# A gate split between VectorE and ScalarE, an earlier weight load, and state decays on ScalarE

**Trace summary.** One profiled execution on the slowest core, in us unless ns is written; L12 is line 12 of the kernel. 1 busy time (PEld: TensorE's weight loads), 2 busy tenths in 40 slices (PEclk: granted clock), 3 DMA queues, 4 the chain that ended last, 5 costly groups with the idle time before them and its releaser, 6 DMA issues.

```text
span 882.3 us, 16059 instructions
## 1 busy us (share of the span) xinstructions
PE 870.9 (99%) x6528; PEld 712.3 (81%) x6528; DVE 607.5 (69%) x993; ACT 415.4 (47%) x739; POOL 0.8 (0%) x10
## 2 busy tenths in 40 slices
PE   9899999999999999999999999999999999999997
PEld 8677788888888888878888888888888888888886
DVE  8899987777777777745677865655656556565563
ACT  5555544344444434433455644544544544544543
POOL 0000000000000000000000000000000000000000
PEclk9999999999999999999999999999999999999999
DMA  6754332225123221201443301001001002000001
GB/s 189 217 171 147 120 114 77 63 65 180 42 77 113 78 77 51 109 2 36 152 170 102 150 0 72 36 1 72 36 1 72 36 0 72 36 1 0 36 1 39
DMA packets 31343, 66.53 MB, mean 75 GB/s; under 512 B 3232, under 2 KB 18080, under 8 KB 29728
## 3 DMA queue, kind: packets, MB, share of 16 engines
q1 hardware_dynamic: 30992, 65.39, 22.6%
q10 hardware_dynamic: 272, 0.05, 0.0%
HBM read 47.35 MB, written 18.09 MB: 74 GB/s over the span
## 4 chain that ended last, share of the span: by engine, by line
PE 95%; DVE 2%; DMA 1%; issue 1%; ACT 0%; SPq 0%; ACTq 0%; DVEq 0%
PE ps L547 45%; PE ps L510 43%; PE ps L351 2%; PE ps L440 2%; PE ps L392 1%; PE ps L425 1%; DMA w_raw<-w 1%; DVE dec_sb L300 1%; PE ps L247 0%; DVE dec_sb L313 0%; DMA raw_sb<-raw 0%; PE ps L403 0%; DVE kx_sb L309 0%; DVE g_hl L578 0%; DVE h_sb L562 0%
## 5 line engine op out<-in xcount | busy, mean ns | idle before, releaser
L547 PE MATMUL ps<-g_hl,w_hl 128*128 128x512 f32 x1728 | 428.6, 392 | 0.0
L510 PE MATMUL ps<-x_hl,w_hl 128*128 128x512 f32 x1728 | 423.6, 389 | 4.2 <-ACT a_sb L558 4.0
L510 PEld LDWEIGHTS ps<-x_hl,w_hl 128*128 128x128 f32 x1728 | 323.9, 188 | 73.5 <-issue 4.5
L547 PEld LDWEIGHTS ps<-g_hl,w_hl 128*128 128x128 f32 x1728 | 321.1, 188 | 70.5 <-DVE g_hl L578 0.4
L574 ACT ACTIVATE g_hl<-g_sb 128x512 fp32r<-128x512 f32 x192 | 120.5, 628 | 154.3 <-DVE g_sb L567 150.0
L578 DVE TENSOR_TENSOR g_hl<-g_sb,g_hl 128x512 fp32r<-128x512 f32 x192 | 131.9, 687 | 58.5 <-ACT g_hl L574 58.4
L591 DVE TENSOR_SCALAR a_sb<-h_sb 128x512 f32<-128x512 f32 x96 | 40.9, 426 | 140.1 <-ACT h_sb L585 140.1
L585 ACT ACTIVATE h_sb<-ps,bias 128x512 f32<-128x512 f32 x96 | 66.1, 688 | 120.6 <-PE ps L510 120.6
L599 ACT ACTIVATE h_sb<-a_sb 128x512 f32<-128x512 f32 x96 | 60.7, 632 | 66.3 <-DVE a_sb L594 66.3
L558 ACT ACTIVATE a_sb<-ps,bias 128x512 f32<-128x512 f32 x96 | 65.8, 686 | 42.9 <-PE ps L510 42.4
L562 DVE SCALAR_TENSOR_TENSOR h_sb<-a_sb 128x512 f32<-128x512 f32 x96 | 65.8, 686 | 21.5 <-ACT a_sb L558 21.5
(11 more groups left out here) (68 smaller groups left out, 303.5 us busy)
## 6 DMA issues: line engine op xcount, KB each, us to landing
w_raw<-w SPq DMA_DIRECT2D x32, 384.0 KB, 3.6
raw_sb<-raw SPq DMA_DIRECT2D x22, 448.0 KB, 4.5
x_dram<-o_hl SPq DMA_DIRECT2D x6, 1536.0 KB, 5.9
x_hl<-x_dram SPq DMA_DIRECT2D x6, 1536.0 KB, 6.4
raw_sb<-raw SPq DMA_DIRECT2D x22, 228.4 KB, 3.2
v_sb<-v_in SPq DMA_DIRECT2D x24, 192.0 KB, 3.4
out<-o_hl SPq DMA_DIRECT2D x17, 256.0 KB, 2.1
x_dram<-y_sb SPq DMA_DIRECT2D x40, 96.0 KB, 2.1
```

The lines of the kernel that those rows point to most:

```text
L510: mm = pe.matmul(ps[:, bank, :], w_hl[:, j, a, k * P:(k + 1) * P], x_hl[:, slot, c, k, :], start=k == 0 and i == 0, stop=k == KT - 1 and i ...
L547: mm = pe.matmul(ps[:, O_BANK + k, :], w_hl[:, j, a, DM + k * P:DM + (k + 1) * P], g_hl[:, m % 3, c, :], start=j == 0 and i == 0, stop=j = ...
```

**Starting point.**

| | before |
|---|---|
| time, median of 3 | 885.47 us (884.46 to 885.57) |
| the profiled execution, its own time | 884.09 us |
| its span | 882.3 us |
| TensorE busy (matmul) | 870.9 us, 99% |
| VectorE busy | 607.5 us, 69% |
| ScalarE busy | 415.4 us, 47% |
| VectorE, 40 to 70 us | 9.76, 9.79, 9.90 of each 10 us |
| granted TensorE clock | 1.00 |

**Computes.**

```python
for t in range(S):                                   # B=4, H=8, S=768, D=48
    state = alpha[:, :, t, :, None] * state + einsum('bhd,bhe->bhde', k[:, :, t], v[:, :, t])
    y[:, :, t] = einsum('bhd,bhde->bhe', q[:, :, t], state)
x = y.transpose(0, 2, 1, 3).reshape(B * S, H * D)
h = x @ w_in                                         # first layer, beta = 1
x = where(h >= 1, h, where(h <= -1, 0, (h + 1) ** 2 / 4)) @ w_out
h = x @ w_in2                                        # second layer
out = (h * cos(h)) @ w_out2
```

**Patch.** In the first 16 steps the gate is `dve_bound` (the minimum with 0.5) on VectorE, `act_square` on ScalarE and `dve_larger` on VectorE, with VectorE's split of a weight moved between its two operations; the later steps keep `dve_gate`. The second hidden block goes to a spare PSUM bank. Weight 3 is loaded ahead of raw 5. From the fifth chunk on the decays of the states are four ScalarE operations with a factor per row in place of one VectorE operation.

```diff
+SPARE_BANK = O_BANK + 2
...
-        def dve_decay(dve, g, c):
-            m = g % 2
-            t = t_sb[:, m, :, c][:, :, None].broadcast_to([ROWS, PAIRS, D])
-            dve.tensor_tensor(u_sb[:, m, c, :, :], st_sb[:, 1 - c, :, :], t, ALU.mult).then_inc(sem[f"u{c}"], 1)
+        def act_decay(act, g, c):
+            for p in range(PAIRS):
+                i = act.activation(u_sb[:, g % 2, c, p, :], st_sb[:, 1 - c, p, :], ACT.Copy, scale=t_sb[:, g % 2, p, c:c + 1])
+            i.then_inc(sem[f"u{c}"], 1)
+
+        def act_within(act, g):
+            act.wait_ge(sem["s0"], states_added(g))
+            act.wait_ge(sem["tt"], g + 1)
+            act_decay(act, g, 1)
+
+        def act_next(act, g):
+            if g < CHUNKS and not head_of_batch(g):
+                act.wait_ge(sem["s1"], states_carried(g - 1))
+                act.wait_ge(sem["tt"], g + 1)
+                if g >= 2:
+                    act.wait_ge(sem["y"], g - 1)
+                act_decay(act, g, 0)
...
-            dve.wait_ge(sem["s0"], states_added(g))
-            dve.wait_ge(sem["tt"], g + 1)
-            dve_decay(dve, g, 1)
+
+        def dve_carry(dve, g):
+            m = g % 2
             if not end_of_batch(g):
                 dve.wait_ge(sem["u1"], g + 1)
                 dve.tensor_tensor(st_sb[:, 1, :, :], kv_bank(g, 1), u_sb[:, m, 1, :, :], ALU.add).then_inc(sem["s1"], 1)
...
+        def hidden_bank(m):
+            return SPARE_BANK if m == 1 else H_BANK
...
-                if m >= 1:
-                    pe.wait_ge(s["ar"], m)
+                if m == 1 and s is sem:
+                    pe.wait_ge(s["u0"], decayed(FIRST))
+                elif m >= 2:
+                    pe.wait_ge(s["ar"], 1 if m == 2 else m)
...
-                pe_hidden(pe, j, t % 2, H_BANK, x_lo).then_inc(s["h"], 1)
+                pe_hidden(pe, j, t % 2, hidden_bank(m), x_lo).then_inc(s["h"], 1)
...
+            if m == 0:
+                pe.wait_ge(s["ar"], 2)
             pe.wait_ge(s["gl"], m + 1)
...
+        def dve_bound(dve, s, m):
+            dve.wait_ge(s["ar"], m + 1)
+            dve.tensor_scalar(h_sb[:, m % 2, :], a_sb[:, m % 2, :], 0.5, None, ALU.min).then_inc(s["ss"], 1)
+
+        def act_square(act, s, m):
+            act.wait_ge(s["ss"], m + 1)
+            act.activation(h_sb[:, m % 2, :], h_sb[:, m % 2, :], ACT.Square).then_inc(s["sq"], 1)
+
+        def dve_larger(dve, s, m):
+            dve.wait_ge(s["sq"], m + 1)
+            if m >= 2:
+                dve.wait_ge(s["gh"], m - 1)
+            dve.scalar_tensor_tensor(g_sb[:, m % 2, :], a_sb[:, m % 2, :], 0.25, h_sb[:, m % 2, :], ALU.subtract, ALU.max)\
+                .then_inc(s["gm"], 1)
...
                     act_w_hi(act, s, FT + m - (STEPS - FT + 3))
+                if m < FT:
+                    act_square(act, s, m)
                 if later is not None and m < FT:
                     later(act, m)
...
-                dve_gate(dve, s, m)
+                if m < FT:
+                    dve_bound(dve, s, m)
+                    if 1 <= m and m + EARLY_W < FT:
+                        w_lo(dve, s, m + EARLY_W)
+                    dve_larger(dve, s, m)
+                else:
+                    dve_gate(dve, s, m)
...
-                if m + EARLY_W < FT:
-                    w_lo(dve, s, m + EARLY_W)
+                if m == 0:
+                    w_lo(dve, s, EARLY_W)
                 dve_g_lo(dve, s, m)
...
+            sp_load_w(sp, sem, 3)
             sp_load_raw(sp, 5)
             sp_load_v(sp, 4)
-            sp_load_w(sp, sem, 3)
...
+            if m - 1 in SLOT_B:
+                act_within(act, SLOT_B[m - 1])
+            if m - 2 in SLOT_B:
+                act_next(act, SLOT_B[m - 2] + 1)
...
-                dve_next_decay(dve, SLOT_B[m - 1] + 1)
...
         def dve_later(dve, m):
+            if m - 1 in SLOT_B:
+                dve_carry(dve, SLOT_B[m - 1])
```

More of the change, by code:

```diff
@@ L119, in build @@
         ps = ctx.enter_context(nc.psum_tensor("ps", [P, 8, 512], F32))
-        shared = """wld0 wld1 wld2 whi wlo1 wlo2 h ar ss gm gh gl o ob ohi olo x1st x2st
+        shared = """wld0 wld1 wld2 whi wlo1 wlo2 h ar ss sq gm gh gl o ob ohi olo x1st x2st
             xin xhi xlo x2in0 x2in1 h2 tu rd fr sn oev outst0 outst1""".split()
@@ L475, in dve_states @@
                 dve.tensor_tensor(st_sb[:, 1, :, :], kv_bank(g, 1), u_sb[:, m, 1, :, :], ALU.add).then_inc(sem["s1"], 1)
[L477 to L483, removed]
         def act_y(act, g):
@@ L557, in act_ramp @@
                 act.wait_ge(s["gm"], m - 1)
-            act.activation(a_sb[:, m % 2, :], ps[:, H_BANK, :], ACT.Relu, bias=QUARTER, scale=0.25).then_inc(s["ar"], 1)
+            act.activation(a_sb[:, m % 2, :], ps[:, hidden_bank(m), :], ACT.Relu, bias=QUARTER, scale=0.25).then_inc(s["ar"], 1)
         def dve_gate(dve, s, m):
```

**After the run.** The kernel now needs 0.54% more time.

The changed kernel takes 889.69 us (889.07 to 890.42, 4 runs) against 885.03 us for the kernel before in the same sets of runs: a ratio of 1.0054, 95% interval 1.0041 to 1.0066, so 4.7 us slower. The profiled execution took 889.15 us, its span is 887.3 us, 5.0 us more than before.

What follows compares the result with a forecast made beforehand. TensorE was taken to bound the kernel; 885.5 + 0.5 + 0.3 + 0.3 was summed to near 886.5 us. With a chance of about 883.3, the likeliest time was put at 886.3 us, range 883.4 to 889.0.

Steps and rivals of the forecast that it cites:

- the four decays on ScalarE: From the second tile on, ahead of g_hi and the next ramp: 0.6 to 0.9 us, fits or costs 0.1 at 14 chunks.
- the lower bound of 0.15: In the ramp's chain before the fourth block, each of four decays on ScalarE was taken as 0.15 to 0.23 us.
- The 2.9 us won in front of the third block: Third block starts near 37.25 behind the second, 2.9 us credited; the fourth then waits until 45.6 to 46.0, losing it whole.
- The sixth block starts near 57, 0.5 us lost: Sixth hidden block: +0.7 us less about 0.3, so a start near 57, after 56.51 before: 0.5 us lost.
- VectorE's relief: Up to the sixth hidden block VectorE was expected to have won about 0.3 us, set against a 0.7 us delay.
- the old wait of 1.01 us: TensorE's idle time before the sixth hidden block in the kernel before, counted in the 3.95 us ceiling of the gain.
- The 0.7 us for the weight's low part ahead of the gate's end: Sixth block: low part (0.95 us) ahead of the gate's end, bound saving only 0.26 against the old operation: +0.7 us.
- Later blocks of the first tile may lose 0.3 us at a time: Hidden blocks of the first tile after the sixth: a possible loss of 0.3 us at a time.
- The way to "faster": VectorE, relieved of 0.7 us a chunk and 0.26 a step, runs ahead: about 883.3 us; chance of over 0.2% faster 0.25.
- the 3.95 us: TensorE's idle time before the third (2.94 us) and sixth (1.01 us) hidden blocks together, taken as the ceiling of the gain.

**Why the prediction was wrong.**

The prediction was 886.3 us, no change that can be told, with 889.0 as the upper end of the range; 889.69 us were measured, 0.54% slower. The main cause is the state decays on ScalarE: with them put back on VectorE, and all else as changed, the kernel took 885.97 us against 885.32 for the kernel before, and with them alone moved it took 888.09. Most of what they lose in the later tiles is their place: they stand ahead of the gate's high part and wait for a sum on VectorE that itself waits for a product of TensorE. With the same decays behind the high part the time lost between the twentieth and the 76th hidden block fell from 3.1 to 0.8 us, and the kernel took 887.74. The steps at the twelfth and the 18th hidden block, 2.3 us more, need the divided gate as well: with the gate undivided and the decays left on ScalarE they are gone, and the kernel took 886.63.

- **The step that failed: the four decays on ScalarE, 0.6 to 0.9 us, of which it was said that this "just fits behind the scan's products, or costs 0.1 at each of 14 chunks", and which went into the sum as 0.3 us.** The term measured 3.1 us behind the twentieth hidden block and 0.7 in the two blocks before. The place was seen and mispriced: the prediction counted the decays' own time and nothing for ScalarE's wait in front of them. In the chunk near 199 us ScalarE stood 3.46 us at the head of its queue until the state's sum was there; the gate's high part could have run 0.83 us before the first decay started, and ran behind all four. With the same four behind it, 0.8 us were lost in place of 3.1. Their size was off too, but it alone does not cost this: the four take 1.01 us, with starts 0.23 us apart and 0.32 us for one, where the upper bound came from a 48-column copy without a factor per row, 0.23 us, and no row gives the lower bound of 0.15. With no slack left each tenth counts: 0.13 to 0.2 us were lost at most chunks, and 0.5 at two of the three later chunks in which a tile is evacuated (0.23 at the third). By its own figure of 0.1 at 14 chunks the term should have been 1.4. The terms as written add up to 886.6, not to the 886.5 and 886.3 that were forecast, which changes nothing here.
- The Trainium skill, ScalarE: Activation LUTs, section "What ACT_TABLE_LOAD costs", gives an activation 186 ns and 0.833 ns per column, 93 ns more for each factor that is read per row, and an overlap of 93 ns between neighbours. By the page that is an estimate of 319 ns for one of 48 columns and 1.0 us for four; the trace agrees, with 320 ns in the median and 1.01 us.
- **The 2.9 us won in front of the third block are given back whole as a new wait: right but for 0.3 us.** The third block started 2.77 us earlier, right behind the second; the fourth started at 45.31 us, where 45.58 was measured before and 45.6 to 46.0 forecast, after a wait of 2.44 us for the ramp. The chain that led to this ramp is the one that was forecast, the four decays last.
- **The sixth block starts near 57, 0.5 us lost: wrong sign.** It started at 55.47, 1.04 us ahead, and TensorE did not wait for it. What was undersized is VectorE's relief, taken as 0.3 us: with the decays alone moved away from it, the old wait of 1.01 us was gone and the block won 0.9 us, and in the changed kernel with the decays back on VectorE TensorE waited 1.92 us there. The 0.7 us for the weight's low part ahead of the gate's end do not show at this block: the kernel with the divided gate is 0.9 us behind the one without from the fourth block on, and that difference does not grow up to the sixth.
- **Later blocks of the first tile may lose 0.3 us at a time: too small.** 1.35 us were lost at the twelfth block and 0.93 at the 18th, which is the second of the second tile but waits for a ramp behind the first tile's last gates. The chain was not foreseen: on ScalarE the decays for the next chunk (1.00 us) hold up the high part of a loaded tile, VectorE's low part and preparation of a chunk stand behind it, and then the longer gate. Without the decays, or without the divided gate, both steps vanish; with the one decay behind the tile's high part they fell to 0.45 and 0.02 us.
- **The way to "faster"**, VectorE running ahead so far that half of the 3.95 us stays, did happen for a while and was then eaten: 1.4 us won by the sixth block and kept up to the eleventh, 2.3 lost at the twelfth and the 18th block, 3.8 behind that, 4.7 in all, as the times say.

**What to carry to other kernels.**

Moving work to an engine that is half idle is free only where its queue stands in front of something that nobody waits for: look at what comes behind it in program order, and put an operation that waits for another engine behind those whose inputs are ready. Then look at what it stands ahead of now: one decay moved behind the high part of a loaded tile came to stand right ahead of a ramp, and the kernel took 891.98 us. When TensorE is never idle, ask of each small addition how much lead the operation behind it has at that place (here 2.3 us went down to 0.05), and multiply the tenth of a microsecond that is left over by the number of times. A loss in many small steps may not show in the idle time of matmuls, whose ends the profile models (here 4.6 us more busy time with the same 6528 matmuls); compare the starts of the same block in both traces.

**What the runs showed of the hardware.**

The granted clock of TensorE can fall in one execution and not in another with the same wait. In the profile of the kernel with the decays behind the high part, TensorE was idle for 2.44 us up to 45.29 us, as in the profile of the changed kernel, where the clock stayed at 1.00. Here it fell to 0.50, the level of 1.2 GHz, until about 49 us. Windows of that kernel, 40 to 60 us (stretch and us; busy us and count of each engine; granted clock; DMA share, GB/s):

```profile
...
40.00:45.00 5.00, 2.85 (x52) 2.02 (x41) 4.93 (x10) 4.13 (x10) 0.00 (x0) 1.00 0.67 186
45.00:46.00 1.00, 0.71 (x3) 0.61 (x4) 1.00 (x4) 0.88 (x2) 0.00 (x0) 0.88 0.00 0
46.00:49.00 3.00, 3.00 (x10) 1.87 (x9) 2.31 (x5) 2.49 (x7) 0.00 (x0) 0.50 0.93 267
49.00:50.00 1.00, 1.00 (x53) 1.00 (x56) 1.00 (x2) 1.00 (x4) 0.00 (x0) 0.91 1.07 310
...
```

The hidden block in it took 3.77 us in place of 2.33, and that kernel's lag at block 5, 1.2 us more than the changed kernel's, is this. The scatter between executions goes with it: of the 31 of the kernel before beside four of the experiments, the five with a mean granted clock of 1.000 took 884.21 us on average and the nine with 0.997 took 886.02. A median over few runs carries that, and the starts of blocks in the traces do not, once the stretch is found. Executions at 1.000 alone, few as they are, lie 4.9 us above 884.21 for the changed kernel (two, from another set of runs), 2.3 with the decays behind the high part (two), 2.4 with the gate undivided (two) and 2.7 for the kernel before with the decays moved (three); the starts of the 76th block say 5.0, 2.0 (less the 1.2 us of this fall), 1.9 and 3.0.
